# The fullest expert leads the tile list, and its weights, rows and first two tiles are prepared beside the last dense group

**Profiler page.** One profiled execution on the slowest core, in us unless ns is written; L12 is line 12 of the kernel. 1 busy time (PEld: TensorE's weight loads), 2 busy tenths in 40 slices (PEclk: granted clock), 3 DMA queues, 4 the chain that ended last, 5 costly groups with the idle time before them and its releaser, 6 DMA issues.

```text
span 905.9 us, 29661 instructions
## 1 busy us (share of the span) xinstructions
PE 824.7 (91%) x11977; PEld 673.5 (74%) x11978; DVE 486.0 (54%) x882; ACT 341.1 (38%) x630; POOL 318.1 (35%) x373
## 2 busy tenths in 40 slices
PE   4888889999999999999999999983699999999995
PEld 1455557788778877877787788882589989989995
DVE  2576757766676677576757732324473333333331
ACT  1444444444544455455445522211442122212220
POOL 6344444444334433344443204902022222222221
PEclk9899998999999999999999999995799999999998
DMA  8444311120221112111211120107411111111111
GB/s 259 132 111 133 85 43 44 47 53 18 62 76 41 31 50 75 41 41 40 76 43 23 24 57 12 36 36 266 188 36 38 44 43 37 39 43 43 35 45 30
DMA packets 55388, 58.37 MB, mean 64 GB/s; under 512 B 28393, under 2 KB 47609, under 8 KB 54369
## 3 DMA queue, kind: packets, MB, share of 16 engines
q1 hardware_dynamic: 51744, 46.16, 17.4%
q0 software_dynamic: 3520, 10.44, 3.7%
HBM read 42.41 MB, written 9.84 MB: 58 GB/s over the span
## 4 chain that ended last, share of the span: by engine, by line
PE 44%; DVE 3%; POOL 2%; issue 1%; DMA 1%; ACT 1%; DVEq 0%; POOLq 0%
PE banks L1680 13%; PE banks L1694 12%; PE banks L1531 8%; PE banks L1549 5%; PE banks L1711 2%; PE banks L1660 1%; DMA xs<-kept_rows,index_now 1%; POOL nm L580 1%; DVE xr L1014 0%; POOL inv L584 0%; PE banks L1474 0%; PE banks L1452 0%; PE banks L1380 0%; ACT experts L863 0%; DVE experts L1265 0%
## 5 line engine op out<-in xcount | busy, mean ns | idle before, releaser
L1531 PE MATMUL banks<-xr,w12r 128*128 128x512 f32 x864 | 223.8, 406 | 1.4 <-DVE xr L1014 1.4
L1531 PEld LDWEIGHTS banks<-xr,w12r 128*128 128x128 f32 x864 | 156.6, 189 | 38.5 <-DVE xr L1014 3.6
L1680 PE MATMUL banks<-experts,kept 128*128 x486 | 124.2, 411 | 8.9 <-DVE experts L1265 8.1
L1694 PE MATMUL banks<-experts,kept 128*128 x624 | 115.0, 340 | 0.0
L1680 PEld LDWEIGHTS banks<-experts,kept 128*128 128x128 f32 x486 | 92.7, 195 | 30.0 <-issue 9.6
L1549 PE MATMUL banks<-kept,hr 128*128 128x392 f32 x576 | 112.2, 347 | 0.0
L1694 PEld LDWEIGHTS banks<-experts,kept 128*128 128x128 f32 x624 | 107.3, 189 | 0.0
L1549 PEld LDWEIGHTS banks<-kept,hr 128*128 128x128 f32 x576 | 100.8, 188 | 2.0
L568 POOL TENSOR_TENSOR kb<-keys,beta_sb 128x384 f32<-128x384 f32 x24 | 21.9, 913 | 204.3 <-PE banks L1484 204.3
L699 ACT ACTIVATE inv<-banks 128x512 f16<-128x512 f32 x96 | 57.2, 596 | 66.7 <-PE banks L1380 64.3
L940 DVE TENSOR_TENSOR picked<-inv,masks_sb 128x512 f16<-128x512 f16 x96 | 48.5, 506 | 52.1 <-ACT inv L699 51.5
(11 more groups left out here) (163 smaller groups left out, 1262.5 us busy)
## 6 DMA issues: line engine op xcount, KB each, us to landing
raw<-in_moe_w SPq DMA_DIRECT2D x6, 1536.0 KB, 7.6
kq<-in_qT SPq DMA_DIRECT2D x24, 256.0 KB, 2.7
vals<-in_v SPq DMA_DIRECT2D x25, 192.0 KB, 3.2
kept_rows<-rows SPq DMA_DIRECT2D x6, 770.0 KB, 4.8
kraw<-in_k SPq DMA_DIRECT2D x24, 192.0 KB, 2.6
w3T<-in_w3T SPq DMA_DIRECT2D x8, 512.0 KB, 4.8
w<-in_w SPq DMA_DIRECT2D x8, 384.0 KB, 3.7
xT<-yT SPq DMA_DIRECT2D x96, 32.0 KB, 1.9
```

Of the source, the lines that this page charges most:

```text
L1531: last = mm(psum[:, UP + w, :], w12r[:, p, w, k, j * P:(j + 1) * P], xr[:, r, k, :], start=(k == 0 and p == r), stop=(k == KT - 1 and p == 1))
L1680: last = mm(psum[:, f, :], xsr[:, w, p, k, :], experts[:, bass.ds(slot * (2 * WE) + at, FF // 2)], start=(k == 0 and p == r), stop=(k == K ...
L1694: last = mm(psum[:, 4 + w, 0:DM], hTr[:, p, k, :], experts[:, bass.ds(slot * (2 * WE) + at, DM)], start=(k == 0 and p == r), stop=(k == FT ...
```

**Starting point.**

| | before |
|---|---|
| median of 3 runs | 907.57 us (906.55 to 908.91) |
| the profiled execution | 907.65 us, span 905.9 us |
| PE busy in the span | 824.7 us (91%) |
| DVE / ACT / POOL busy | 486.0 / 341.1 / 318.1 us |
| 604 to 624 us: PE busy, granted clock | 4.38 of 20 us, 0.72 |
| 624 to 632 us | 4.68 of 8 us, 0.50 |
| 632 to 646 us | 4.98 of 14 us, 0.74 |
| 646 to 680 us | 34.00 of 34 us, 0.93 |
| 680 to 840 us | 160.00 of 160 us, 1.00 |

**Task.**

```python
def _attn_ref(q, k, v, beta):          # (4, 8, 768, 48)
    for t in range(S):
        y[:, :, t] = einsum('bhd,bhde->bhe', q[:, :, t], state)
        v_old = einsum('bhde,bhd->bhe', state, k_n[:, :, t])
        state = state + beta_t * einsum('bhd,bhe->bhde', k_n[:, :, t], v_t - v_old)

def _moe_ref(x, w1, w2, w3, w_out):    # x (3072, 384), d_ff 1024
    return ((x @ w1) * (x @ w2) @ w3) @ w_out

def _moe2_ref(x, modality_id, w_gate, modality_bias, w1, w2):   # 8 experts
    logits = x @ w_gate + modality_bias[modality_id]
    e_idx = argmax(logits, axis=1)
    gate_w = softmax(logits)[e_idx]
    for e in range(8):
        mask = e_idx == e
        h = maximum(x[mask] @ w1[e], 0.0)
        out[mask] = gate_w[mask, None] * (h @ w2[e])
```

**Modification.** After five of six groups the expert with most tokens is found from the counts (`lead`), and it is put first in the order of experts. SyncE then loads its weights, and the index of the first 20 of 24 units is made at piece 16 of the last group; GpSimd lists 16 of them, VectorE the other 4. The first two tiles, which that index fills, are gathered, transposed and split inside the last group, and so are the leader's weights (pieces 17 to 21). So that nothing is read unwritten, the last group's part of `kept_rows` is filled once from the first group's rows. Behind the dense work, TensorE starts up(0), with the ranks of the last group between its halves and the last units' placing between the halves of up(1). Tiles 0 and 1 take their expert and list place as known numbers; the table is awaited ahead of tile 2, and the split of the second expert's weights moves from tile 0 to tile 2. For these two tiles the row transposes of n+2 are left out of tile 0 and stand behind the down of tile 1. Buffers are laid out anew.

```diff
@@ -51,9 +51,15 @@
 SLOTS = 2
 WE = KT * FF + FT * DM
 NO_TOKEN = 1 << 20
+LISTED = UNITS - B
 
 ROWS = (18, 19, 22, 23)
 CHOOSE, EXPS, COUNT, WEIGH, RANK = 2, 3, 4, 6, 9
+LEAD, LIST, PLACED, TURNED = 10, 11, 16, 23
+LEAD_UPPER = {17: (("w1", 0),), 18: (("w1", 1),), 20: (("w2", 0),)}
+LEAD_LOWER = {18: (("w1", 0),), 19: (("w1", 1),), 21: (("w2", 0),)}
+EARLY = 2
+POOLED = 4
 
 
 W_UP, W_ONE = 0, 1
...
+        ntile = sbuf(late, "ntile", [P, 7, E])
+        ahead = sbuf(late, "ahead", [P, 2, E, E])
+        last_rank = sbuf(late, "last_rank", [P, 1])
+        ends = sbuf(late, "ends", [P, 2])
+        lead_is = sbuf(late, "lead_is", [P, 2, E])
+        lead_red = sbuf(late, "lead_red", [P, 3])
+        early = sbuf(late, "early", [P, 2 + EARLY], I32)
+        spare = sbuf(late, "spare", [P, SPARE])
+        experts = sbuf(late, "experts", [P, SLOTS * 2 * WE], F32R)
+        raw = sbuf(late, "raw", [P, SLOTS * WE])
+        xs = sbuf(late, "xs", [P, TURN, ROW])
+        ys = sbuf(late, "ys", [P, TURN, DM])
...
-        hTr = kept[:, 4 * KT * P:4 * KT * P + 2 * FT * P].rearrange("p (r k t) -> p r k t", r=2, k=FT)
+
+        listed = raw[:, WE:WE + LISTED * (P + NO_SLOT) // 2].bitcast(F16)
+        lane_is = listed[:, 0:LISTED * P].rearrange("p (t l) -> p t l", t=LISTED)
+        column_is = listed[:, LISTED * P:].rearrange("p (t l) -> p t l", t=LISTED)
 
         ident = planes[:, :]
 
...
@@ -469,11 +504,19 @@
                     if piece and piece[0] and piece[1] == WEIGH:
                         keep_rows(piece[0] - 1)
 
+            by_group = kept_rows.rearrange("(b c p) n -> c p b n", b=B, c=C)
+
             def keep_rows(c):
 
                 sp.wait_ge(q["row_ready"], c + 1)
-                sp.dma_start(kept_rows.rearrange("(b c p) n -> c p b n", b=B, c=C)[c], rows[:, :, 0:ROW]
-                             ).then_inc(q["rows_kept"], 16)
+                if c == 0:
+
+                    sp.dma_start(by_group[C - 1], rows[:, :, 0:ROW]).then_inc(q["rows_filled"], 16)
+                if c == C - 1:
+                    sp.wait_ge(q["rows_filled"], 16)
+                    for n in range(EARLY):
+                        sp.wait_ge(x_in[n], 16)
+                sp.dma_start(by_group[c], rows[:, :, 0:ROW]).then_inc(q["rows_kept"], 16)
 
             load_k(0)
             sp.dma_start(planes[:], a["planes"]).then_inc(q["const_in"], 16)
...
@@ -507,22 +551,22 @@
                     piece = piece_of(u, at)
                     if piece and piece[0] and piece[1] == WEIGH:
                         keep_rows(piece[0] - 1)
+            sp.wait_ge(q["lead_ready"], 1)
+            leads = sp.value_load(early[0:1, 0:1], min_val=0, max_val=E - 1)
+            for at, size, name in ((0, KT * FF, "w1"), (KT * FF, FT * DM, "w2")):
+                sp.dma_start(raw[:, at:at + size], a[f"moe2_{name}"][bass.ds(leads, 1)].rearrange("o p n -> p (o n)")
+                             ).then_inc(q[f"expert_{name}_in"], 16)
             keep_rows(C - 1)
 
             sp.wait_ge(q["ranks_ready"], 1)
-            for k in range(E):
+            sp.wait_ge(q["slots_begun"], 1)
+            for k in range(1, E):
                 e = sp.value_load(table[0:1, 2, k:k + 1], min_val=0, max_val=E - 1)
                 some = sp.value_load(table[0:1, 2, E + k:E + k + 1], min_val=0, max_val=1)
                 with sp.If(some > 0):
                     at_slot = k % SLOTS * WE
                     for at, size, name in ((0, KT * FF, "w1"), (KT * FF, FT * DM, "w2")):
-                        if k == 1 and name == "w1":
-
-                            for w in range(2):
-                                sp.wait_ge(x_in[w], 16)
-                        if k:
-
-                            sp.wait_ge(q[f"expert_{name}_in"], 16 * k)
+                        sp.wait_ge(q[f"expert_{name}_in"], 16 * k)
                         if k >= SLOTS:
 
                             sp.wait_ge(q[f"lower_{name}"], (k - SLOTS + 1) * (2 if name == "w1" else 1))
...
@@ -636,7 +681,9 @@
 
             def gather(n, r):
 
-                at = pool.value_load(table[0:1, 0, bass.ds(n, 1)], min_val=0, max_val=NO_SLOT)
+                known = is_early(n, EARLY + 1)
+                at = pool.value_load(early[0:1, 1 + n:2 + n] if known else table[0:1, 0, bass.ds(n, 1)],
+                                     min_val=0, max_val=NO_SLOT)
                 nc.gpsimd.tensor_copy(index_now[:, r, :], index[:, bass.ds(at, 1), :].rearrange("p o k -> p (o k)")
                                       ).then_inc(q["index_taken"], 1)
 
@@ -647,11 +694,15 @@
                     bass.IndirectOffsetOnAxis(ap=index_now[:, r, 0:1], axis=0)).then_inc(x_in[r], 16)
 
             pool.wait_ge(q["no_slot_set"], 1)
-            pool.wait_ge(q["table_ready"], 1)
+            pool.wait_ge(q["index_begun"], 1)
+            pool.wait_ge(q["rows_kept"], 16 * (C - 1))
+            pool.wait_ge(q["rows_filled"], 16)
+            for n in range(EARLY):
+                gather(n, n)
             pool.wait_ge(q["index_ready"], 1)
             pool.wait_ge(q["rows_kept"], 16 * C)
-            for n in range(AHEAD):
-                gather(n, n)
+            gather(EARLY, EARLY)
+            pool.wait_ge(q["table_ready"], 1)
 
             def tile(i, r):
                 n = i * TURN + r
...
@@ -809,8 +878,15 @@
                             take_a(c, k // 2)
                     if k == EXPS and c:
                         exps(c - 1)
+                    if c == C - 1 and k == TURNED:
+                        for n in range(EARLY):
+                            take_tokens(n, n)
                     if k in ROWS:
                         take_row(c, ROWS.index(k))
+                    if c == C - 1:
+                        for name, half in LEAD_UPPER.get(k, ()):
+                            act.wait_ge(q["up_b"], FT * C)
+                            split(0, name, [half])
                 for ahead in (1, 2):
                     for c in group_begun(u, at, ahead):
                         if (c > 0) == (ahead == 2):
...
@@ -854,22 +930,11 @@
             exps(C - 1)
 
 
-            act.wait_ge(q["table_ready"], 1)
...
+            def first_hid():
+                act.wait_ge(q["hid_begun"], 1)
+                nc.scalar.activation(hid[:, 0:FF // 2], psum[:, 0, :], ACT.Relu).then_inc(q["hid0_ready"], 1)
+                act.wait_ge(q["hid_done"], 1)
+                nc.scalar.activation(hid[:, FF // 2:], psum[:, 1, :], ACT.Relu).then_inc(q["hid1_ready"], 1)
 
             def take_hid(n):
...
@@ -894,10 +955,17 @@
                     nc.scalar.activation(hTr[:, 0, f * FT // 2:(f + 1) * FT // 2],
                                          psum[:, 2 + f, :].rearrange("p (k t) -> p k t", k=FT // 2),
                                          ACT.Copy).then_inc(q["hidT_upper"], 1)
+                if is_early(n, EARLY):
+                    if n:
+                        take_tokens(2, 0)
+                    take_hid(n + 1)
+                    if n:
+                        take_tokens(3, 1)
+                    return
                 ranks = next_expert(act, n)
                 split_next(act, n, *ranks, split, "w1")
                 take_hid(n + 1)
-                take_x(n + 2, r % 2)
+                take_tokens(n + 2, r % 2)
                 split_next(act, n, *ranks, split, "w2")
 
...
+
+            def lead():
+
+                v = nc.vector
+                dve.wait_ge(q["b_in"], 80)
+                total, first = total_of(C - 2), small[:, M_FIRST:M_FIRST + E]
+                mine, order = lead_is[:, 0], lead_is[:, 1]
+                link(v.tensor_reduce(lead_red[:, 0:1], total, AX.X, ALU.max))
+                link(v.tensor_tensor(mine, total, lead_red[:, 0:1].to_broadcast([P, E]), ALU.is_equal))
+                link(v.tensor_tensor(mine, mine, first, ALU.mult))
+                link(v.tensor_reduce(lead_red[:, 1:2], mine, AX.X, ALU.min))
+                link(v.tensor_tensor(mine, first, lead_red[:, 1:2].to_broadcast([P, E]), ALU.is_equal))
+                link(v.tensor_scalar(mine, mine, -2.0 * E, None, ALU.mult))
+                link(v.tensor_tensor(order, mine, experts_up, ALU.add))
+                v.tensor_tensor(sooner[:], order[:, :, None].to_broadcast([P, E, E]),
+                                lead_is[:, 1:2, :].to_broadcast([P, E, E]), ALU.is_gt)
+                link(v.tensor_scalar(lead_red[:, 2:3], lead_red[:, 1:2], float(E), float(HI), ALU.add, ALU.mult))
+                v.tensor_scalar(early[:, 0:1], lead_red[:, 1:2], float(E), None, ALU.add)
+                for n in range(EARLY + 1):
+                    last = v.tensor_scalar(early[:, 1 + n:2 + n], lead_red[:, 2:3], float(n), None, ALU.add)
+                last.then_inc(q["lead_ready"], 1)
+
+            def list_units(units, ready):
+                v = nc.vector
+                for t in units:
+                    lanes, columns = lists_of(t)
```

(177 more changed lines are left out.)

147 lines of the change are left out of this document (70 added, 77 removed).

**Predicted.** TensorE was taken to bound the kernel before and after. 30 us saved behind the dense work, less a 5.8 us stall and 1 to 2 us in the last dense group, net about 23: 885 us, range 879 to 891.

**Effect.** Run time went down by 2.3%.

The changed kernel takes 887.78 us (median of 4 runs, 886.91 to 890.93) against 907.49 us: a ratio of 0.9772, 95% interval 0.9751 to 0.9793, so 19.7 us less. (907.49 is the median of four runs of the kernel before; the 907.57 of its first page was that of three.) The profiled execution is the longest of its four: 890.93 us, span 889.2.

A forecast was written before the change was run, and what follows sets the result against it.

The forecast's parts named there:

- gain of 30 us between the dense work and the tiles: From dense end to tile 2's hidden transposes: about 30 us in place of 60.3, with weights and rows ready early.
- stop of 5.8 us: In the one-tile second expert's only tile, up waits for the split of the third expert's w1: 5.8 us lost.
- 1 to 2 us more in the last dense group: Last dense group: 1 to 2 us longer, as VectorE and GpSimd have added work there.
- fear on the other side: Last dense group's pieces held up, clock falling through first tiles, eating all 30 us: about 912 us; slower, chance 0.02.

**Why the prediction was right.**

The change took 19.7 us off (907.49 to 887.78 us, ratio 0.9772, interval 0.9751 to 0.9793). I had forecast 885 with a range of 879 to 891, as the sum of a gain of 30 us between the dense work and the tiles, a stop of 5.8 us given back in the middle of the tiles, and 1 to 2 us more in the last dense group. All three terms were there, each with the sign that was forecast. Their sizes were off by +1.4, -1.9 and about -1, and a fourth of -1.8 was missing; that they cancel in part is luck, and it brought the sum within 3 us.

**Main cause.** Between the dense work and the regular tiles (those from the third on, whose turns follow each other without a wait) TensorE used to wait 14.48 us for the rows of the first tile, with its expert's first weights ready only 0.13 us before them, and then 8.15 us for the second expert's weights. With the fullest expert's weights and the rows of two tiles made ready beside the last dense group, that stretch shrank from 60.3 to 28.9 us, 31.4 less. The last dense group paid 2.5 for it and the tiles about 9.5, of which 7.7 is one stop; that leaves 19.5.

- **The gain between dense work and tiles: forecast 30, measured 31.4.** The count of work in the new stretch (three turns of 9.57 us less one product with w2 and one set of hidden transposes, plus 6 for waits and ranks) gave 29.3; it is 28.9. The waits left are short ones, 1.46 us the longest and 3.9 together, where I had put about 5.
- **It is the preparation, not the order, that pays.** The kernel before with only its experts renamed, so that the list runs 13, 1, 12 tiles as in the changed kernel, took 909.22 us against 908.91 beside it (ratio 1.0003, interval 0.998 to 1.0025): the stretch fell by 8.4 us and the stop in the middle took 7.7 back. So of the 31.4 us some 8.4 belong to the order and 22.9 to the preparation (51.8 to 28.9). In the order 13, 12, 1 the kernel before took 900.32 and the changed kernel 881.69 on the same chip, so preparation is worth 18.6 us at equal order.
- **Both preparations are needed.** With the leader's weights loaded only behind the dense work, and the rows still early, the kernel took 908.91 us (ratio to before 1.0019, interval 0.9997 to 1.004); with the rows gathered only then, and the weights still early, 910.65 (1.0027, interval 1.0011 to 1.0043). With either one late the whole gain is gone. The stretch between dense work and tiles was 47.2 and 51.1 us in them, against 51.8 with the same order and neither prepared: one input early saves 4.6 us or 0.7 there, both save 22.9. In the second of the two some 2.3 us (an estimate) are that edit's own, because the first tile waited there for the rows of both tiles; without them it would be 3.0. The two inputs are fetched side by side, and what lands last sets the start.
- **The stop in the middle: forecast 5.8, measured 7.7.** The mechanism was as said: the fullest expert is moved to the front, so the expert with one tile comes second, and in its only tile ScalarE and VectorE must split the third expert's weights just ahead of their use. The product with w1 in that turn started at 752.57 us, 5.75 behind its regular place; that is the forecast. What I left out is that it then ran in 6.35 us in place of 4.44, since the granted clock stood at 0.50, the lower of its two levels, from 753 to 756 us behind 5.5 us without work. The Trainium skill has the same pattern (TensorE: Matmul & The Clock Gate, "HAM oscillation — how this bites in real kernels"): a wait between bursts of matmuls throttles the array again, and the next burst starts slow. The trace agrees here: 1.91 us on top of the wait. With the one-tile expert renamed to the end of the list the turn took 9.61 us and the kernel 881.69, 6.1 less.
- **The last dense group: forecast 1 to 2, measured 2.5.** It went from 50.28 to 52.74 us. I had put this down to other engines holding up the pieces; the trace shows instead TensorE's own moved work, 1.82 us of placing and 0.82 of row transposes (by their starts, 1.61 and 0.58 us of delay), and the pieces keep their pace. It is work that stood behind the dense end before.
- **Not foreseen: 1.8 us.** Every regular turn takes 9.62 us in place of 9.57; with the first turn behind the new start that is 1.3 over the list, and the part behind the last hidden transposes took 0.5 more.

The fear on the other side, that list-making, splits and gathers stall the last group and let the clock fall, did not come true: TensorE was busy throughout 560 to 604 us at clock 1.00.

**What to carry to other kernels.**

Where two inputs of the next stage arrive at about the same late time, fetching only one of them early buys little: here 0.7 or 4.6 us, and 22.9 for both. Before a change of order, walk through the new list for items too short to hide the preparation of the item behind them; the one-tile expert in second place cost 7.7 us, and at the end of the list nothing. A stall's price is the wait plus the slower work behind it, so add what the first burst at the lower clock takes: here 5.75 us and 1.9.

**What was not expected of the hardware.**

Every kernel with the new placement of buffers runs a tile's product with w2 in 4.46 to 4.47 us and a turn in 9.62, every one with the old placement in 4.42 to 4.43 and 9.57 to 9.58, with the same matmuls at clock 1.00. That holds for four kernels against three, whatever the order of the experts and the moment of the loads. The split hidden rows and tile rows lie elsewhere in memory since the change, but that the placement is the reason was not tried, nor which buffer would matter.
